# Seven-tap weighted convolution before two expert layers: x in a ring of three chunks, an adding transfer for GpSimd's products, half of a tap moved to GpSimd

## The edit

x stays in one array of six halo tokens and three chunks: a chunk finds its halo at the end of the one before, and only every third load brings it along. GpSimd no longer sums its two products: it issues a transfer that adds the second to the first. It then makes the first four of the eight tokens of VectorE's last product (VectorE makes the other four), and adds to them the same four tokens of VectorE's third product, so that TensorE takes only the second half of that third term (6 of its 12 blocks; in the last chunk all). The third weight that GpSimd needs comes with its other two, and these are now made before VectorE's last product. Loops over chunks on SyncE, GpSimd and VectorE are unrolled, and `y_all` moves.

```diff
+PT = 4
+XP = PT * D // P
+ADDED = 2
+NX = 3
...
-        x_raw, o = at("x_raw", r0, [P, 2, (J + HALO) * D])
+        x_raw, o = at("x_raw", r0, [P, (HALO + NX * J) * D])
         w_raw, o = at("w_raw", o, [P, 2, JW])
-        w_pool, o = at("w_pool", o, [P, 2, J * H, K - KV])
+        w_pool, o = at("w_pool", o, [P, 2, J * H, K - KV + 1])
...
-        y_all, o4 = at("y_all", r3, [P, T * D])
-
-        gl, o6 = at("gl", r3 + (T - 3 * B) * D * 4, [P, T, 2 * E])
+        y_all, o4 = at("y_all", r3a, [P, T * D])
+
+        gl, o6 = at("gl", r3a + (T - 3 * B) * D * 4, [P, T, 2 * E])
...
-        x_in = [sem("x_in0"), sem("x_in1")]
+        x_in = [sem(f"x_in{k}") for k in range(NX)]
...
+        def window(c, t, n):
+
+            at = (c % NX) * J + t
+            return x_raw[:, at * D:(at + n) * D]
...
-            def load(c, par):
+            def load(c):
 
                 wait_for(sp, w_ex, c - 1)
-                sp.dma_start(w_raw[:, par, :], w_d[:, bass.ds(c * JW, JW)]).then_inc(w_in[par], 16)
-                wait_for(sp, last_tap, c - 1)
-                wait_for(sp, pool_last, c - 1)
-                if isinstance(c, int) and c == 0:
-                    sp.dma_start(x_raw[:, 0, HALO * D:], x_d[:, 0:J * D]).then_inc(x_in[0], 16)
+                sp.dma_start(w_raw[:, c % 2, :], w_d[:, c * JW:(c + 1) * JW]).then_inc(w_in[c % 2], 16)
+                slot = c % NX
+                done = c - NX + (1 if slot == NX - 1 else 2)
+                wait_for(sp, last_tap, done)
+                wait_for(sp, pool_last, done)
+                wait_for(sp, part_tap, done)
+                if c == 0:
+                    sp.dma_start(x_raw[:, HALO * D:(HALO + J) * D], x_d[:, 0:JD]).then_inc(x_in[0], 16)
                     sp.wait_ge(halo_set, 1)
                     for b in range(nb):
                         lo, hi = b * PB + 1, b * PB + 1 + HL
-                        sp.dma_start(x_raw[lo:hi, 0, 0:HALO * D], x_d[lo - 1:hi - 1, (T - HALO) * D:T * D]).then_inc(halo_in, 16)
+                        sp.dma_start(x_raw[lo:hi, 0:HALO * D], x_d[lo - 1:hi - 1, (T - HALO) * D:T * D]).then_inc(halo_in, 16)
+                elif slot == 0:
+                    sp.dma_start(x_raw[:, 0:(HALO + J) * D], x_d[:, c * JD - HALO * D:(c + 1) * JD]).then_inc(x_in[slot], 16)
                 else:
-                    sp.dma_start(x_raw[:, par, :], x_d[:, bass.ds(c * JD - HALO * D, JD + HALO * D)]).then_inc(x_in[par], 16)
-
-            load(0, 0)
+                    sp.dma_start(x_raw[:, (HALO + slot * J) * D:(HALO + (slot + 1) * J) * D],
+                                 x_d[:, c * JD:(c + 1) * JD]).then_inc(x_in[slot], 16)
...
+            def heads(v):
+                return v.rearrange("p (a g) -> p a g", g=G)
+
             def pool_product(c, par, k, dst):
                 if k == KV:
-                    pool.wait_ge(x_in[par], 8 * (c - par) + 16)
-                    if isinstance(c, int) and c == 0:
+                    pool.wait_ge(x_in[c % NX], 16 * (c // NX + 1))
+                    if c == 0:
                         pool.wait_ge(halo_in, 2 * nb * 16)
                     pool.wait_ge(w_two, c + 1)
                     wait_for(pool, x_ps, NB * (c - 1))
                 else:
-                    wait_for(pool, pool_add, c)
+                    wait_for(pool, pool_add, 16 * c)
                 t = K - 1 - k
-                xs = x_raw[:, par, t * D:t * D + JD].rearrange("p (a g) -> p a g", g=G)
+                xs = heads(window(c, t, J))
                 ws = w_pool[:, par, :, t:t + 1].broadcast_to([P, J * H, G])
-                nc.gpsimd.tensor_tensor(prod[:, dst, :].rearrange("p (a g) -> p a g", g=G), xs, ws, ALU.mult).then_inc(pool_tap if k == KV else pool_last, 1)
+                nc.gpsimd.tensor_tensor(heads(prod[:, dst, :]), xs, ws, ALU.mult).then_inc(pool_tap if k == KV else pool_last, 1)
+
+            def part_product(c, par):
+                t = K - KV
+                wait_for(pool, term, KV * c)
+                xs = heads(window(c, t, PT))
+                ws = w_pool[:, par, 0:PT * H, t:t + 1].broadcast_to([P, PT * H, G])
+                nc.gpsimd.tensor_tensor(heads(prod[:, KV - 1, 0:PT * D]), xs, ws, ALU.mult).then_inc(part_tap, 1)
 
             def sums(c, par, last):
                 pool_product(c, par, KV, KV + par)
-                if not last:
-                    w_shift(c + 1, 1 - par)
                 pool_product(c, par, KV + 1, KV + 2)
                 if last:
+                    part_product(c, par)
                     return
+                w_shift(c + 1, 1 - par)
                 pool.wait_ge(pool_tap, c + 1)
                 pool.wait_ge(pool_last, c + 1)
-                nc.gpsimd.tensor_tensor(prod[:, KV + par, :], prod[:, KV + par, :], prod[:, KV + 2, :], ALU.add).then_inc(pool_add, 1)
-
-            sums(0, 0, False)
-            sums(1, 1, False)
-            with pool.Fori(2, C - 3, 2) as c:
-                sums(c, 0, False)
-                sums(c + 1, 1, False)
-            sums(C - 2, 0, False)
-            sums(C - 1, 1, True)
+                nc.gpsimd.dma_start(prod[:, KV + par, :], prod[:, KV + 2, :], accum_op=ALU.add).then_inc(pool_add, 16)
+                part_product(c, par)
+                pool.wait_ge(part_tap, c + 1)
+                pool.wait_ge(tap, (KV - 1) * c + ADDED + 1)
+                part = prod[:, KV - 1, 0:PT * D]
+                nc.gpsimd.tensor_tensor(part, part, prod[:, ADDED, 0:PT * D], ALU.add).then_inc(part_add, 1)
+
+            for c in range(C):
...
-            def add_term(c, src, first, last):
-                for n in range(XB):
+            def add_term(c, src, first, last, lo=0):
+                for n in range(lo, XB):
...
+                    if final(c):
+                        pe.wait_ge(part_tap, c + 1)
+                    else:
+                        pe.wait_ge(part_add, c + 1)
+                add_term(c, k, k == 0, k == KV - 1 and final(c), XP if k == ADDED and not final(c) else 0)
...
-                pe.wait_ge(pool_add, c + 1)
+                pe.wait_ge(pool_add, 16 * (c + 1))
...
-            def w_norms(c, par):
+            def w_norms(c, par, pool_taps):
+                e = taps(w_exp[:, par, :], KS)
                 dve.wait_ge(w_rec, c + 1)
-                wait_for(dve, pool_last, c - 1)
-                e = taps(w_exp[:, par, :], KS)
-
-                def first_taps():
-                    nc.vector.tensor_tensor(w_pool[:, par], e[:, :, 0:K - KV], p_wr.unsqueeze(2).broadcast_to([P, J * H, K - KV]),
-                                            ALU.mult).then_inc(w_two, 1)
-
-                start = isinstance(c, int) and c == 0
-                if not start:
-                    first_taps()
+                if pool_taps:
+                    wait_for(dve, part_tap, c - 1)
+                    nc.vector.tensor_tensor(w_pool[:, par], e[:, :, 0:K - KV + 1],
+                                            p_wr.unsqueeze(2).broadcast_to([P, J * H, K - KV + 1]), ALU.mult).then_inc(w_two, 1)
+                    return
                 wait_for(dve, last_tap, c)
                 nc.vector.tensor_tensor(p_w5, e[:, :, K - KV:K], p_wr.unsqueeze(2).broadcast_to([P, J * H, KV]),
                                         ALU.mult).then_inc(w_norm, 1)
-                if start:
-                    first_taps()
...
+                if k == ADDED:
+                    wait_for(dve, part_add, c)
                 t = K - 1 - k
-                xs = x_raw[:, par, t * D:t * D + JD].rearrange("p (a g) -> p a g", g=G)
-                ws = p_w5[:, :, t - (K - KV):t - (K - KV) + 1].broadcast_to([P, J * H, G])
-                nc.vector.tensor_tensor(prod[:, k, :].rearrange("p (a g) -> p a g", g=G), xs, ws, ALU.mult).then_inc(tap if k < KV - 1 else last_tap, 1)
+                j = PT if k == KV - 1 else 0
+                xs = window(c, t + j, J - j).rearrange("p (a g) -> p a g", g=G)
+                ws = p_w5[:, j * H:, t - (K - KV):t - (K - KV) + 1].broadcast_to([P, (J - j) * H, G])
+                nc.vector.tensor_tensor(prod[:, k, j * D:].rearrange("p (a g) -> p a g", g=G), xs, ws, ALU.mult).then_inc(tap if k < KV - 1 else last_tap, 1)
...
+                if live(c + 1):
+                    w_sums(c + 1, 1 - par)
                 if live(c - 2) and not drain(c):
                     gather(c - 2, par)
                 if live(c + 1):
-                    w_sums(c + 1, 1 - par)
+                    w_recip(c + 1)
                 if live(c):
                     product(c, par, 3)
                 if live(c + 1):
-                    w_recip(c + 1)
+                    w_norms(c + 1, 1 - par, True)
                 if live(c):
                     product(c, par, 4)
                 if live(c + 1):
-                    w_norms(c + 1, 1 - par)
+                    w_norms(c + 1, 1 - par, False)
```

(61 more changed lines are left out.)

## What the kernel has to compute

```python
x = conv(x, weight_gen)        # 4 x 3584 tokens, d = 192, 8 heads of 24, 7 taps:
                               # w = softmax(weight_gen over the 7 taps) per token and head
                               # out[s] = sum_k w[s, head, k] * x[s - 6 + k]  (zeros before the start)
x = soft_moe(x.reshape(14336, 192))   # logits = x @ phi (32 slots); dispatch softmax over tokens,
                               # 8 experts relu(slot @ w1) @ w2, combine softmax over slots
out = top1_moe(x)              # gate argmax over 8 experts, relu(x @ w1) @ w2, times gate and 1/(1+exp(-x @ w_output_gate))
```

## The kernel as it stood

| | |
|---|---|
| time, median of 3 runs | 526.02 us (524.72 to 526.88) |
| profiled execution: time / span | 525.92 / 524.1 us |
| busy of the span: PE, DVE, ACT, POOL | 509.3, 407.0, 277.6, 222.2 us |
| one chunk of the loop, in the middle | 11.60 us |
| mean granted TensorE clock | 0.999 |

### Profiler output for the unedited kernel

One profiled execution on the slowest core, in us unless ns is written; L12 is line 12 of the kernel. 1 busy time (PEld: TensorE's weight loads), 2 busy tenths in 40 slices (PEclk: granted clock), 3 DMA queues, 4 the chain that ended last, 5 costly groups with the idle time before them and its releaser, 6 DMA issues.

```text
span 524.1 us, 12531 instructions
## 1 busy us (share of the span) xinstructions
PE 509.3 (97%) x4064; PEld 472.5 (90%) x4064; DVE 407.0 (78%) x829; ACT 277.6 (53%) x612; POOL 222.2 (42%) x215
## 2 busy tenths in 40 slices
PE   6899999999999999999999999999999999999995
PEld 5799998899999658999999999999999999999995
DVE  6999999999998474877667777677776777767764
ACT  2244444444454353666556665556655566555662
POOL 5997888888874030522111521112511122111220
PEclk9999999999999999999999999999999999999999
DMA  8556667766320676140100341000330000100002
GB/s 266 182 186 184 199 223 227 222 207 203 123 106 2 215 227 183 37 136 39 53 30 30 89 117 55 30 30 31 110 121 30 30 31 32 60 30 30 31 30 68
DMA packets 36107, 55.49 MB, mean 106 GB/s; under 512 B 3180, under 2 KB 28972, under 8 KB 34408
## 3 DMA queue, kind: packets, MB, share of 16 engines
q1 hardware_dynamic: 35952, 54.76, 32.6%
q10 hardware_dynamic: 120, 0.28, 0.2%
HBM read 36.68 MB, written 11.01 MB: 91 GB/s over the span
## 4 chain that ended last, share of the span: by engine, by line
PE 89%; DVE 4%; ACT 2%; issue 1%; DMA 1%; POOL 0%; ACTq 0%; SPq 0%; DVEq 0%; POOLq 0%
PE bank L1036 33%; PE bank L785 20%; PE bank L1038 15%; PE bank L1008 11%; PE bank L816 3%; PE bank L827 3%; PE bank L853 2%; ACT xcT L597 1%; DMA w1e<-in_moe_w 1%; DVE prod L1174 1%; DVE logit L1252 1%; DVE rmx L1248 1%; PE bank L1050 1%; PE bank L841 1%; PE bank L843 1%
## 5 line engine op out<-in xcount | busy, mean ns | idle before, releaser
L1036 PE MATMUL bank<-w2s,h_hi 128*128 128x384 f32 x896 | 266.1, 353 | 0.0
L1038 PE MATMUL bank<-w2s,h_lo 128*128 128x192 f32 x896 | 224.2, 250 | 0.0
L1479 DVE SCALAR_TENSOR_TENSOR h_lo<-bank,h_hi 128x512 fp32r<-128x512 f32 x224 | 154.8, 691 | 73.5 <-ACT h_hi L738 60.7
L738 ACT ACTIVATE h_hi<-bank 128x512 fp32r<-128x512 f32 x224 | 135.0, 603 | 118.1 <-PE bank L1008 118.0
L1038 PEld LDWEIGHTS bank<-w2s,h_lo 128*128 128x128 f32 x896 | 170.4, 190 | 9.2
L1036 PEld LDWEIGHTS bank<-w2s,h_hi 128*128 128x128 f32 x896 | 168.9, 188 | 0.0
L528 POOL TENSOR_TENSOR y_all<-y_even 128x192 f32<-128x192 f32 x55 | 32.9, 598 | 228.4 <-ACT y_even L732 228.4
L785 PE MATMUL bank<-ident,prod 128*128 128x128 f32 x1020 | 119.5, 273 | 2.1 <-DVE prod L1174 2.1
L1174 DVE TENSOR_TENSOR prod<-x_raw,bank 128x1536 f32<-128x1536 f32 x70 | 119.8, 1744 | 0.1
L785 PEld LDWEIGHTS bank<-ident,prod 128*128 128x128 f32 x1020 | 111.9, 141 | 8.5 <-issue 4.5
L1008 PE MATMUL bank<-cT,gs 128*128 (+1 forms) x224 | 92.9, 415 | 0.1
(11 more groups left out here) (144 smaller groups left out, 382.1 us busy)
## 6 DMA issues: line engine op xcount, KB each, us to landing
x_raw<-in_x SPq DMA_DIRECT2D x13, 1344.0 KB, 6.1
out<-y_all SPq DMA_DIRECT2D x27, 384.0 KB, 2.4
sw<-in_moe_w SPq DMA_DIRECT2D x8, 768.0 KB, 8.7
cT<-eT_hi SPq DMA_DIRECT2D x32, 112.0 KB, 2.3
cT<-eT_lo SPq DMA_DIRECT2D x32, 112.0 KB, 2.3
w_raw<-in_weight_gen SPq DMA_DIRECT2D x14, 224.0 KB, 8.2
sw2b<-in_moe_w SPq DMA_DIRECT2D x1, 3072.0 KB, 15.9
sw2a<-in_moe_w SPq DMA_DIRECT2D x2, 768.0 KB, 8.3
```

The costliest lines, as they stand in the source:

```text
L738: nc.scalar.activation(h_hi[:, fc % 4, :], p_h[fc % 2][:, :], ACT.Relu).then_inc(hi_sb, 1)
L1036: nc.tensor.matmul(y_bank(par, s)[:, 0:2 * D], h_hi[:, fc % 4, s * P:(s + 1) * P], w2s[:, fc, :], start=(fc == 0), stop=False)
L1038: mm = nc.tensor.matmul(y_bank(par, s)[:, D:2 * D], h_lo[:, fc % 4, s * P:(s + 1) * P], w2s[:, fc, 0:D], start=False, stop=(fc == FC - 1))
L1479: nc.vector.scalar_tensor_tensor(h_lo[:, fc % 4, :], p_h[fc % 2][:, :], 0.0, h_hi[:, fc % 4, :].bitcast(F32), ALU.max, ALU.subtract).then_ ...
```

## Forecast, written ahead of the run

TensorE was taken to bound the chunk loop, with GpSimd close beside it: chunks of about 11.05 us instead of 11.6 save 0.55 us in each of 12 to 13 chunks, 7 us less, giving 519.0 us, range 513.0 to 535.0.

## Timing with the edit

The kernel now needs 2.8% more time.

With the change the kernel takes 540.62 us (median of 4 runs, 539.65 to 542.47) against 525.7 us before: a ratio of 1.028, 95% interval 1.024 to 1.032. It is slower, by 14.9 us. The profiled execution has a span of 537.7 us, 13.6 more than before.

The account below looks back on a forecast made before the run.

Parts of the forecast that it names:

- The balance of the engines: Chunk loop: TensorE falls to 10.95 us a chunk, GpSimd comes to 11.0 beside it, VectorE stays under TensorE.
- half product and half sum: GpSimd in each chunk: half of a 2.83 us product and half of a 3.47 us sum, 3.15 us together.
- the transfer's issue: GpSimd in each chunk: issuing the adding transfer takes 1 us, three times SyncE's 0.33 us.
- The step that failed: Adding transfer in each chunk: lands about 6 us after its issue, as a 1344 KB load landed in 6.1 us.
- the sum: Chunk loop: 11.05 us instead of 11.6, 0.55 us saved in each of 12 to 13 chunks, 7 us less.
- The rival named for the other side: GpSimd's chunk loop: 2.83 + 0.97 + 1 + landing of 7.5 makes 12.3 us, kernel about 535 us; slower 0.34.

## Looking back

### Why the prediction was wrong

The main cause of the slowdown: every third adding transfer shares the DMA engines with the loads of two chunks. In the chunk loop those of chunks 3, 6 and 9 landed 11.4 to 11.8 us after their issue where the shortest took 5.6, TensorE and GpSimd stood for some 4 us each time, and these three chunks took 49.9 us instead of 34.8. When the ring's third slot was made to wait like the other two, which changes nothing else, the kernel took 525.13 us instead of 540.62.

*The balance of the engines held.* The forecast was a chunk of 11.05 us, TensorE at 10.95 and GpSimd beside it. Chunks that nothing disturbed took 10.93 to 11.13 us; in one of 11.12 near the end of the loop TensorE was busy for 10.96 and GpSimd for 10.97. On GpSimd two errors nearly cancelled, which is luck: its half product and half sum took 1.82 and 1.83 us, 0.5 more than the 3.15 us forecast for both, but its next instruction began 0.6 us after the start of the transfer's issue, for which 1 us was assumed. With the loads evenly spaced, the 13 chunks took 145.8 us instead of 152.9 in the profiled run, the shortest of ten: 7.1 us less, as forecast.

*The step that failed* is that the transfer lands about 6 us after its issue in every chunk, taken from the median of a load in the kernel before. The median was about right, 6.6 us. But the ring stands in no term of the sum, and it changes when loads are issued. A slot more is room to run ahead, and SyncE used it at once: 3.4 MB within 2.7 us, ahead of the one transfer in the loop that two engines wait for. Three landings of 11.4 to 11.8 us came of it. The Trainium skill, "DMA: Bandwidth & Descriptors", section "SWDGE vs HWDGE vs iDMA", says that transfers issued by GpSimd and by SyncE feed different queues of an engine, which goes round between them. The trace agrees with a share, not with precedence: the transfer took 11.8 us while the DMA engines were 98% busy (87.48 to 99.30 us), and it landed 0.7 us before a load of weights that SyncE had issued 3.7 us ahead of it.

*The rival named for the other side* was the loop of GpSimd's second product, shift, issue and landing, with a landing of 7.5 us in every chunk, at 535 us. The loop was the right one. Its size was wrong: not 7.5 us in all chunks, but 11.4 to 11.8 in three of them and 5.6 to 7.7 in the others, which with the late start comes out 5.6 us above that price and above the range.

*The start was not priced at all.* The first logits came 3.9 us later. VectorE waits 2.45 us because the shift of chunk 1's weights now stands behind both of GpSimd's products; TensorE waits 4.5 us with it, and its clock falls (0.71 granted from 18.84 to 24.66 us): 28 transposes take 4.96 us instead of 3.07. With TensorE kept busy over that wait, the loads evenly spaced, the first logits came 1.7 us earlier, 1.5 of it through the clock. With the shift put back between the products they came only 0.5 us earlier (1.4 if counted from GpSimd's first product, which started late in that run), since GpSimd's new half tap was then what TensorE waited for; that kernel took 542.88 us. This is why the evenly spaced loads only reach the time of before, 525.13 us: 7.1 us won in the loop, 4.2 lost ahead of it, and the 2.9 that remain in the profiled run are within the spread of the runs (523.4 to 529.3 us).

*The lower clock after the late landings* is a small part of the loss. At a granted clock of 0.56 the logits followed the awaited term by 4.0 us instead of 2.2. With TensorE kept busy through the wait they followed by 2.4, the profiled loop was 2.6 us shorter, and the median was still 540.75 us (538.0 to 543.6). Behind one of the three late landings the path went through GpSimd, VectorE and the next transfer, where TensorE's gain is lost again.

Left open: whether an addition on the way makes the transfer slower than a plain copy between the same buffers, whether the weights' loads can be placed in the gaps that the ring leaves, and what the longer runs with evenly spaced loads lose. None of it was tried.

### What to carry to other kernels

Another buffer is not only room; it lifts a wait that also spaced the transfers out, so ask when each load will be issued once it may, and what it then shares the DMA engines with. Before a transfer goes onto the path of two engines, add up the DMA time of a whole period (here 6 us of loads and 4 of the adding transfer in a chunk of 11) and read the longest landing, not the median. When work moves onto an engine, price the first pass as well, where nothing overlaps yet.

### What the hardware showed that was not expected

The adding transfers took more time of the DMA engines for a MB than the transfers that SyncE issued. Part 3 of the page after (packets, MB, share of 16 engines):

```profile
q1 hardware_dynamic: 35952, 49.45, 28.8%
q0 software_dynamic: 1872, 10.22, 9.4%
```

Of the span of 537.7 us that is 154.9 us for 49.45 MB, 3.1 us a MB, against 50.5 us for 10.22 MB, 4.9 us a MB: 1.6 times as much. Within the loop alone (25 to 150 us) it is 4.9 against 3.3. No adding transfer landed in less than 5.6 us in any run. The Trainium skill, "DMA: Bandwidth & Descriptors", section "Anatomy of one DMA — SWDGE (gpsimd) path", fits a transfer issued by GpSimd with 2.0 us and 436 GB/s, an estimate of 3.8 us for the 0.79 MB of one adding transfer; the measured 5.6 us is longer, and it is an adding one.

GpSimd's product of half the size took 1.82 us right behind the issue of an adding transfer, not half of 2.87, and 1.53 in the last chunk, where no transfer is issued before it. The transfer in flight is not the reason: the next full product runs beside it too, and takes 2.87 us against 2.85 behind the landing. The record of the half product begins 0.26 us before that of the issue ends (88.09 and 88.35 us), which is about the difference; that this is the cause was not tested. GpSimd's issue of a transfer that waits for the product just made starts 0.56 us later; the weight shift between the two hides that.
